# One stage of a gated-attention, expert and mixer kernel: tile order, hosted projections, sigmoids and the causal mask

## The diff under test

The tiles run as chunks 0 and 1 of both batches, then chunks 2 to 5 of batch 0, then those of batch 1. Batch 0's projections are placed into the turns 6 to 12, the first two attention blocks (`att`) into the turns 13 and 14. The causal mask of tiles 2 and later is a select on GpSimd, one turn ahead, instead of a matmul. All sigmoids are taken before the first exponential, and half of the output gates' loads move to the SyncE queue behind the first tile's. The gates' later parts are prepared a turn earlier, and the layout in memory follows (`xT` is by tile, `sig` lies in the region of `xT`).

```diff
-        tail = {NT - 1: v0[0:1], NT: v0[1:3] + [k0], NT + 1: [v0[3], k1, q0], NT + 2: [q1] + v0[4:]}
-        seq = [(t % B) * CHUNKS + t // B for t in range(NT)]
-        NS = NT - B
+        EARLY_V = {CHUNKS + c: v0[c] for c in range(CHUNKS)}
+        EARLY_QK = {NT - 4: k0, NT - 3: q0, NT - 1: k1, NT: q1}
+        seq = [b * CHUNKS + c for c in range(2) for b in range(B)]
+        seq += [b * CHUNKS + c for b in range(B) for c in range(2, CHUNKS)]
+        def prev(t):
+            return seq.index(seq[t] - 1)
+        def keeps(t):
+            return chunk(t) < CHUNKS - 1
...
         for t in range(NT + 3):
             if t < NT:
                 order.append(("scores", t))
             if B < t + 1 < NT:
                 order.append(("egrow", t + 1))
+            if t in EARLY_V:
+                order.append(EARLY_V[t])
             if 1 <= t <= NT:
                 order.append(("cell", t - 1))
-                if t - 1 < NS:
+                if t in EARLY_QK:
+                    order.append(EARLY_QK[t])
+                if keeps(t - 1):
                     order.append(("state", t - 1))
...
-            order += tail.get(t, [])
+            if t > NT:
+                order.append(("att", t - NT - 1))
...
-        OG_ORDER = [0, 3, 1, 4, 2, 5]
-        OG_EARLY = 2
+        OG_ORDER = [0, 3, 1, 2, 4, 5]
+        OG_ACT = 3
...
-        CHAIN_A = {0: 2, 3: 3}
-        CHAIN_B = {1: 2, 4: 3}
-        FIRST_CUT = {1: 2, 4: 3}
-        SECOND_CUT = {2: 2, 5: 3}
-        first_at = {3 + 2 * j: j for j in range(N_FIRST)}
+        CHAIN_A = {0: 2, 2: 3}
+        CHAIN_B = {1: 2, 3: 3}
+        FIRST_CUT = {1: 2, 3: 3}
+        SECOND_CUT = {2: 2, 4: 3}
+        first_at = {2: 0, 3: 1, 5: 2, 7: 3}
...
# SyncE
                 load_kv(t)
+                if t == 0:
+                    for r in OG_ORDER[OG_ACT:]:
+                        og_load(sp, r)
...
# GpSimd, in turn t
-                if B <= t < NS:
-                    after_read(pool, ("state", t - B))
-                    after_read(pool, ("state", t - 2))
-                    nc.gpsimd.tensor_tensor(by_pair(ctmp[t % 2]), by_pair(cst[(t - B) % RC]),
+                if t >= B and keeps(t):
+                    after_read(pool, ("state", prev(t)))
+                    nc.gpsimd.tensor_tensor(by_pair(ctmp[t % 2]), by_pair(cst[state_at(prev(t))]),
...
+                if B <= t + 1 < NT:
+                    after_read(pool, ("expo", t + 1))
+                    nc.gpsimd.affine_select(out=dec[(t + 1) % 2][:, :, :], in_=dec[(t + 1) % 2][:, :, :],
+                                            compare_op=ALU.is_ge, fill=0.0, base=0, pattern=[[0, H], [1, P]],
+                                            channel_multiplier=-1).then_inc(masked, 1)
                 if t in first_at:
-                    pool.wait_ge(decayed, t - B + 1)
+                    pool.wait_ge(masked, t - B + 2)
                     piece_lo(first_at[t])
...
# ScalarE
             for b in range(B):
                 if b:
-                    sigmoids(OG_ORDER[:OG_EARLY])
-                    nc.scalar.activation(warm[:, 2:3], warm[:, 1:2], ACT.Exp)
+                    sigmoids(OG_ORDER[:OG_ACT])
...
+            sigmoids(OG_ORDER[OG_ACT:])
+            nc.scalar.activation(warm[:, 2:3], warm[:, 1:2], ACT.Exp)
...
-                if t == SIG_AT:
-                    sigmoids(OG_ORDER[OG_EARLY:])
...
# VectorE, numerators(t)
-                after_read(dve, ("expo", t))
-                if t >= 2:
+                if t >= B:
+                    dve.wait_ge(masked, t - B + 1)
                     after_pe(dve, ("cell", t - 2))
+                else:
+                    after_read(dve, ("expo", t))
...
# TensorE, cell(t) and expo(t)
-                    after_read(pe, ("state", t - B))
+                    after_read(pe, ("state", prev(t)))
...
-                    nc.tensor.matmul(ps[:, bank], causal_b[:, :], ident_b[:, :].unsqueeze(1).to_broadcast([P, PAIRS, P]),
-                                     start=False, stop=False, skip_group_check=True)
+                    if t < B:
+                        nc.tensor.matmul(ps[:, bank], causal_b[:, :], ident_b[:, :].unsqueeze(1).to_broadcast([P, PAIRS, P]),
+                                         start=False, stop=False, skip_group_check=True)
```

More of the change, by code:

```diff
@@ L132, in mlstm_moe_mixer @@
         GR = 3 * BH
+        X2_AT = sizes[0] - 2 * 4 * NT * D
+        QK_AT = X2_AT - 2 * 4 * 3 * S
         main.at(0)
@@ L139, in mlstm_moe_mixer @@
             vone.append(main(f"vone{r}", [P, VW]))
-            if r == RA - 2:
-                EARLY = main.pos
         selx = tok_reg("selx", [P, BH * P], BF16)
@@ L146, in mlstm_moe_mixer @@
         gc_parts = tok_reg("gc_parts", [P, 2, S], BF16)
-        sig = main("sig", [P, NT, D])
         dec = [main(f"dec{r}", [P, H, P]) for r in range(2)]
@@ L151, in mlstm_moe_mixer, with state_at @@
         qg = [main(f"qg{r}", [P, PAIRS, P]) for r in range(2)]
+        assert main.pos <= main.base + QK_AT
+        main.at(X2_AT)
         eg = [main(f"eg{r}", [P, PAIRS, P]) for r in range(2)]
         RC = 2 * B
+        def state_at(t):
+            return 2 * (seq[t] // CHUNKS) + chunk(t) % 2
         cst = [main(f"cst{r}", [P, CW]) for r in range(RC)]
@@ L163, in mlstm_moe_mixer @@
         keep = keep_flat[:, :].rearrange("p (c t) -> p c t", c=CHUNKS)
+        x_reg.at(4 * NT * KC * P)
+        sig_all = x_reg("sig", [P, NT, KC * P])
         x_reg.at(0)
-        xT = [x_reg(nm, [P, KC, TOK], F32R) for nm in ("xT_hi", "xT_lo")]
+        xT = [x_reg(nm, [P, NT, KC, P], F32R) for nm in ("xT_hi", "xT_lo")]
         w_reg.at(0)
@@ L170, in mlstm_moe_mixer @@
         w_out_s = [wo_reg(nm, [P, EPAIRS, D], F32R) for nm in ("w_out_hi", "w_out_lo")]
-        main.at(0)
+        main.at(QK_AT)
         qs, ks = [], []
         for x in range(E):
+            if x == 2:
+                assert main.pos <= main.base + X2_AT
+                main.at(0)
             qs.append(main(f"qs{x}", [P, S], F32R))
             ks.append(main(f"ks{x}", [P, 2, S], F32R))
-            if x == 1:
-                assert main.pos <= EARLY
         ve = [w_reg(f"ve{b}", [P, CHUNKS, E * EH]) for b in range(B - 1)] + [main("ve_last", [P, CHUNKS, E * EH])]
@@ L186, in mlstm_moe_mixer @@
         y_last = [[main(f"y_{nm}{r}", [P, 2, P], F32R) for nm in ("hi", "lo")] for r in range(2)]
-        X2_AT = sizes[0] - 2 * 4 * NT * D
-        assert main.pos <= main.base + X2_AT, main.pos - main.base - X2_AT
+        assert main.pos <= main.base + QK_AT, main.pos - main.base - QK_AT
         main.at(X2_AT)
@@ L263, in mlstm_moe_mixer, with chunk, n_keep, n_decay @@
         v0 = v_steps(0)
-        tail = {NT - 1: v0[0:1], NT: v0[1:3] + [k0], NT + 1: [v0[3], k1, q0], NT + 2: [q1] + v0[4:]}
-        TAIL_LIST = [key for t in tail for key in tail[t]]
-        seq = [(t % B) * CHUNKS + t // B for t in range(NT)]
-        NS = NT - B
+        EARLY_V = {CHUNKS + c: v0[c] for c in range(CHUNKS)}
+        EARLY_QK = {NT - 4: k0, NT - 3: q0, NT - 1: k1, NT: q1}
+        seq = [b * CHUNKS + c for c in range(2) for b in range(B)]
+        seq += [b * CHUNKS + c for b in range(B) for c in range(2, CHUNKS)]
+        def chunk(t):
+            return seq[t] % CHUNKS
+        def prev(t):
+            return seq.index(seq[t] - 1)
+        def keeps(t):
+            return chunk(t) < CHUNKS - 1
+        def n_keep(t):
+            return sum(keeps(i) for i in range(t + 1))
+        def n_decay(t):
+            return sum(keeps(i) and chunk(i) > 0 for i in range(t + 1))
+        NS = n_keep(NT - 1)
         order = [("expo", 0)]
@@ L330, in x2_after @@
             return pair_rows(w) if units[2 * w][1] == EPAIRS - 1 else ()
-        order += [("att", 0), ("att", 1)]
         for u_ in range(NU + 3):
@@ L368, in mlstm_moe_mixer @@
             kind = key[0]
-            if kind == "att" or key in TAIL_LIST:
+            if kind == "att":
                 take(key, ("S0", "S1"))
+            elif key in EARLY_V.values():
+                take(key, ("S1",))
+            elif key in EARLY_QK.values():
+                take(key, ("S0",))
             elif kind == "scores":
@@ L441, in mlstm_moe_mixer @@
         qg_ok = sem("qg_ok")
+        masked = sem("masked")
         vw_ok = sem("vw_ok")
@@ L486, in mlstm_moe_mixer @@
             piece_at.setdefault(XT_LAST + 1 + (j - N_TOK) * (NU + 2 - XT_LAST) // (NPIECE - N_TOK), []).append(j)
-        SIG_AT = 2
         GATE_PARTS = [(0, P), (P, 2 * P), (2 * P, 4 * P), (4 * P, S)]
-        CHAIN_A = {0: 2, 3: 3}
-        CHAIN_B = {1: 2, 4: 3}
-        FIRST_CUT = {1: 2, 4: 3}
-        SECOND_CUT = {2: 2, 5: 3}
-        first_at = {3 + 2 * j: j for j in range(N_FIRST)}
+        CHAIN_A = {0: 2, 2: 3}
[3 more added lines that the diff above has]
+        first_at = {2: 0, 3: 1, 5: 2, 7: 3}
         sp_pieces = [[]] + [list(range(N_FIRST + RW * f, N_FIRST + RW * (f + 1))) for f in range(3)]
@@ L510, in early_free, with sig @@
```

(112 more changed lines are left out.)

2 lines of the change are left out of this document (removed).

## What the kernel has to compute

```python
# q, k, v, o_gate: [B=2, H=8, S=768, D=40]; gates: [B, H, S]
for t in range(S):
    m_new = np.maximum(f_gate[:, :, t] + m, i_gate[:, :, t])
    f_stab = np.exp(f_gate[:, :, t] + m - m_new)
    i_stab = np.exp(i_gate[:, :, t] - m_new)
    m = m_new
    C = f_stab[:, :, None, None] * C + i_stab[:, :, None, None] * np.einsum('bhd,bhe->bhde', vt, kt)
    n = f_stab[:, :, None] * n + i_stab[:, :, None] * kt
    h_tilde = np.einsum('bhde,bhe->bhd', C, qt)
    denom = np.maximum(np.abs(np.einsum('bhd,bhd->bh', n, qt)[:, :, None]), 1.0)
    y[:, :, t] = 1.0 / (1.0 + np.exp(-o_gate[:, :, t])) * h_tilde / denom
...
q = x @ wq[e]   # second layer, for each expert e; k and v alike
```

## Where the time went without the edit

| | us |
|---|---|
| median of 3 runs (lowest, highest) | 386.39 (385.67, 386.73) |
| profiled execution: its time / its span | 387.18 / 385.3 |
| busy: TensorE matmul / VectorE / ScalarE / GpSimd | 355.7 / 207.4 / 168.4 / 68.1 |
| busy within 60 to 80 us: TensorE / VectorE / ScalarE / GpSimd | 19.32 / 15.09 / 10.42 / 10.41 |
| busy within 80 to 100 us: TensorE / VectorE / ScalarE / GpSimd | 17.10 / 12.40 / 10.30 / 0.84 |
| granted TensorE clock (1.00 is full): 20 to 40 / 40 to 60 / 60 to 80 us | 0.91 / 0.83 / 1.00 |
| start of the decay exponential of the tiles 4 / 5 / 6 / 7 / 8 / 9 / 10 / 11 | 33.81 / 39.41 / 50.88 / 56.48 / 63.31 / 68.91 / 74.51 / 80.11 |
| GpSimd: one query multiply (10 of them) / one weight remainder of 772 columns | 1.27 / 1.83 |

### Its profile

One profiled execution on the slowest core, in us unless ns is written; L12 is line 12 of the kernel. 1 busy time (PEld: TensorE's weight loads), 2 busy tenths in 40 slices (PEclk: granted clock), 3 DMA queues, 4 the chain that ended last, 5 costly groups with the idle time before them and its releaser, 6 DMA issues. The chain is left out here.

```text
span 385.3 us, 7526 instructions
## 1 busy us (share of the span) xinstructions
PE 355.7 (92%) x2920; PEld 308.3 (80%) x2920; DVE 207.4 (54%) x439; ACT 168.4 (44%) x377; POOL 68.1 (18%) x79
## 2 busy tenths in 40 slices
PE   8979699998788999999977988999999999999996
PEld 3668577787676988988855878979899899899896
DVE  4976968765479778687887543641121321132122
ACT  7377364544467677476666433431111111111110
POOL 4353545430001111000543340000000000000000
PEclk9998799999999999999998999999999999999999
DMA  7962335300604133030342110000000100010001
GB/s 220 269 203 70 110 111 141 106 2 1 165 0 125 43 75 91 2 74 10 84 111 73 43 62 0 2 1 3 0 2 0 68 2 0 2 68 2 0 0 70
DMA packets 12067, 23.19 MB, mean 60 GB/s; under 512 B 1504, under 2 KB 8416, under 8 KB 12032
## 3 DMA queue, kind: packets, MB, share of 16 engines
q1 hardware_dynamic: 10832, 19.22, 17.7%
q10 hardware_dynamic: 864, 1.97, 1.7%
q0 software_dynamic: 336, 1.51, 1.4%
HBM read 17.59 MB, written 1.97 MB: 51 GB/s over the span
## 5 line engine op out<-in xcount | busy, mean ns | idle before, releaser
L1572 PE MATMUL psS<-w_ch_hi,rT_lo 128*128 128x320 f32 x144 | 44.5, 309 | 0.0
L1572 PE MATMUL psS<-w_ch_lo,rT_hi 128*128 128x320 f32 x144 | 44.4, 309 | 0.0
L1572 PE MATMUL psS<-w_ch_hi,rT_hi 128*128 128x320 f32 x144 | 44.3, 308 | 0.0
L1271 DVE SCALAR_TENSOR_TENSOR rT_lo<-psB,rT_hi 128x512 fp32r<-128x512 f32 x18 | 12.5, 692 | 49.1 <-ACT rT_hi L908 49.1
L1271 DVE SCALAR_TENSOR_TENSOR rT_lo<-psBcell,rT_hi 128x512 fp32r<-128x512 f32 x18 | 12.5, 692 | 47.3 <-ACT rT_hi L908 47.3
L822 ACT ACTIVATE pr<-psS,negmax 128x768 f32<-128x768 f32 (+5 forms) x48 | 30.1, 638 | 12.7 <-issue 8.7
L908 ACT ACTIVATE rT_hi<-psBcell 128x512 fp32r<-128x512 f32 x18 | 10.8, 599 | 52.1 <-PE psBcell L1282 52.1
L908 ACT ACTIVATE rT_hi<-psB 128x512 fp32r<-128x512 f32 x18 | 10.8, 599 | 50.6 <-PE psB L1282 50.6
L1282 PE MATMUL psS<-ks,qs 128*128 128x512 f32 (+3 forms) x128 | 30.1, 361 | 0.0
L1141 DVE TENSOR_REDUCE negmax<-psS 128x1 f32<-128x768 f32 (+5 forms) x48 | 27.5, 616 | 4.2 <-PE psS L1467 4.2
L1572 PEld LDWEIGHTS psS<-w_ch_hi,rT_hi 128*128 128x128 f32 x144 | 27.0, 188 | 1.3
(11 more groups left out here) (305 smaller groups left out, 910.9 us busy)
## 6 DMA issues: line engine op xcount, KB each, us to landing
kq<-in_k_q SPq DMA_DIRECT2D x24, 160.0 KB
ks<-ks SPq DMA_DIRECT2D x8, 384.0 KB, 4.3
vone<-in_v SPq DMA_DIRECT2D x12, 164.0 KB
sig<-in_og ACTq DMA_DIRECT2D x6, 320.0 KB, 7.4
knat<-in_kn SPq DMA_DIRECT2D x12, 160.0 KB
raw<-in_w_ch SPq DMA_DIRECT2D x6, 320.0 KB, 2.9
out_x<-fin SPq DMA_DIRECT2D x12, 160.0 KB, 1.9
raw<-in_w_tok SPq DMA_DIRECT2D x4, 384.0 KB, 4.1
```

Of the source, the lines that this page charges most:

```text
L1271: nc.vector.scalar_tensor_tensor(rT[t % RR][1][:, :], ps[:, :], 0.0, as_f32(rT[t % RR][0][:, :]), ALU.max, ALU.subtract).then_inc(free(key ...
L1572: last = nc.tensor.matmul(ps[:, 512 * (a % 2):512 * (a % 2) + D], lw, rw, start=(m == 0 and j == 0), stop=(m == CM - 1 and j == 2))
```

## Measured

New time over old: 1.0516, so slower.

The changed kernel takes 406.48 us (405.15 to 407.99, 4 runs) beside 386.56 us before: ratio 1.0516, 95% interval 1.0466 to 1.0566. It is slower by 19.9 us, where 9 us faster was forecast. The profiled execution took 405.15 us with a span of 403.4 us; before, the span was 385.3 us.

A forecast was written before the change was run, and what follows sets the result against it. It took TensorE to run back to back through the first stage, then a tail of projections waiting for copies. Terms: -12.7 + 8.5 - 4.3 - 3 - 3 + 2.5 + 3 = -9 us, giving 377.5 us, range 372 to 383.5.

The forecast's parts named there:

- The tail goes from 25.7 to 13 us.: Last decay exponential to first row maximum: moving batch 0's projections out removes the waiting, -12.7 us.
- What lies in turns 6 to 10 costs 8.5 us.: First stage: projections hosted in these turns still cost their matmuls, +8.5 us; about 11.5 us of matmuls are hosted in all.
- The mask matmuls save 4.3 us.: First stage, TensorE: ten tiles lose two mask matmuls each, which start 0.22 us apart, -4.3 us in all.
- GpSimd adds 3 us.: Turns 2 to 5: a select of about 1.0 us per tile holds GpSimd up to about 6.2 us a turn, +3 us.
- Sigmoids and gate parts.: First stage: mid-stage sigmoid visit gone, -3 us; earlier gate work at 39.4 us, -3 us; sigmoids before first exponential, +2.5 us.
- TensorE run back to back through the first stage: First stage before the change: a steady turn of one tile takes 5.6 us of matmuls with no gap.
- The way to the other side: Loop through GpSimd and VectorE over 7 us a turn: ten turns at +1.7 us give 394 us; slower 0.08.

## Afterwards

### Why the prediction was wrong

The kernel became slower by 19.9 us. The main cause is hosting batch 0's projections in the turns of the first stage: with them back in the tail, and with them the first two attention blocks and the order of ScalarE's and VectorE's last turn, the kernel takes 391.7 us, 14.8 us less. The second is the mask on GpSimd: with it alone back on TensorE the kernel takes 399.0 us, 7.5 us less. With both back it takes 386.1 us, which is the time before the change.

- **"The tail goes from 25.7 to 13 us."** This is the step that failed. The tail is the time from the last decay exponential to the first row maximum, and I took its waits for something that the projections cause and that would go with them. Before the change TensorE stood for only 4.4 of those 25.7 us, so 13 us needed the hosted matmuls (8.5 us) and nearly all of the standing to go. To the first row maximum it fell to 20.6 us, but mostly because the first two attention blocks were placed earlier. To the third block's, from which on all versions go alike, pass 30.5 us with all ten projections in the tail and 29.6 us with three. In the tail left with three, TensorE's busy time fell by only 3.2 us (24.95 to 21.76), at a granted clock that averaged 0.77 instead of 1.00, and its standing grew from 5.5 to 7.9 us. The two longest waits there, 2.8 and 3.6 us, were for a normalised and a padded tile. They stood on VectorE and ScalarE in line behind instructions of the last hosted projection and of the first softmax: with only these two queue orders altered the tail is 25.0 us, and the time 401.4 us. That the rest is the chain of copies, transposes and normalisations of the last tiles is argued and not shown.

- **"What lies in turns 6 to 10 costs 8.5 us."** The matmuls were priced rightly: a value projection holds TensorE for 1.14 us (67.79 to 68.93) and a key/query projection for 1.51 us (77.92 to 79.43), so five and two of them make 8.7 us. But the five turns grew by 15.6 us against the same kernel with projections in the tail (41.4 and 25.8 us): TensorE was busy for 10.6 us more and stood for 5.0 us more. A hosted value projection reads a transposed tile whose last part VectorE writes at the very end of its turn, and it stands ahead of the cell's matmuls, which so wait with it. The changed kernel shows this wait four times, 4.5 us, three of them in these five turns, and 1.3 us for a weight. Putting the value projections one turn later, with no other edit, takes the kernel to 396.7 us. Hosting and the shorter tail together were to win 4.2 us (12.7 less 8.5); they cost 14.7 us (15.6 less 0.9), and this is 18.9 of the 28.9 us between forecast and result.

- **"The mask matmuls save 4.3 us."** In quiet turns that was about right: with the projections in the tail and the select in place a turn takes 5.17 us (77.55 to 82.72), 0.43 less than the 5.60 us before. But with the projections in the tail the select won only 1.8 us from the seventh to the twelfth exponential, and lost 7.4 us from the first to the seventh, in one turn that also prepares the gates.

- **"GpSimd adds 3 us."** The term was of the right kind, but too small, since I counted GpSimd's own time (the select takes 1.09 us; 1.0 was forecast) and not what it does to VectorE. Beside long runs of GpSimd, VectorE's instructions with two inputs in SBUF stood still: where the scan and two products that prepare the gates take 2.3 us with the mask on TensorE, they took 6.2 us, the scan alone 2.86 instead of 0.73. The product of scores and decays, one input of which is in PSUM, kept its 1.22 us beside a GpSimd instruction of 1.83 us. The Trainium skill says that a VectorE instruction with two SBUF inputs contends with a GpSimd instruction that reads SBUF, and that one with at most one SBUF input, outside the modes that use both ports, does not (SBUF — State Buffer, "Who interferes with whom"); these rows agree. TensorE then stood 6.25 us, its granted clock averaged 0.66 from 30 to 40 us, and one turn took 12.67 us where it takes 6.56 us with the mask on TensorE. The select is not the only source of such stalls: a product of the normalisation, 0.49 us when GpSimd is idle, took 5.47 us with the selects and still 4.00 us without any, beside GpSimd's gate work. And taking out the one select in the middle of the long run won nothing (406.9 us), so how the 7.5 us spread over the ten selects stays open.

- **Sigmoids and gate parts.** Each of these terms nearly held. The first exponential starts 3.0 us later (2.5 forecast). With mask and projections as before, the turn that held the sigmoids takes 6.56 instead of 8.74 us (3 us less forecast), and the two turns behind it 14.6 instead of 17.1 (3 us less forecast). But in sum the tile order, the sigmoids and the gates leave the time where it was, 386.1 us: the 3.4 us won up to the twelfth exponential are for the most part given back behind it (2.1 us), which no term had foreseen. Nor did TensorE run back to back through the first stage before the change, as the forecast began: from 40 to 50 us it was busy for 6.64 us.

- **The way to the other side.** The time did end there, at 406 rather than 394 us, but not by that way. I named a loop of state, decay, select and numerators of over 7 us a turn. That loop is complete in the version with projections in the tail, and its quiet turns take 5.17 us.

### What to carry to other kernels

Before moving work out of a stretch full of waits, ask what ends each wait: if something else sets them, the work costs its full time at the new place (8.1 us for 7.6 us of matmuls even where no wait came with it) and gives little back at the old one (0.9 us here). Where hosted work reads what another engine writes last in its turn, place it at least a turn later, and look at the in-order queues on each engine for what stands behind it. Price an instruction on GpSimd also by the VectorE instructions with two SBUF inputs that fall beside it, above all where GpSimd already runs without a gap.

### What the runs showed of the hardware

A VectorE product with two SBUF inputs that began at 48.03 us ended at 53.50, just after GpSimd's unbroken run of six instructions (46.97 to 53.15 us): it got no turn between two of them. That is not so every time: in the version with one select less the same product ended after 2.09 us (46.36 to 48.45), though GpSimd went on without a gap from 45.72 to 52.18 us.

A lighter stretch can take almost as long: with seven projections less in the tail, 8.7 us of matmuls, TensorE's busy time there fell by only 3.2 us (24.95 to 21.76), while the granted clock fell from 1.00 to 0.77.

From 30 to 40 us the granted clock was at its lower level for part of the time behind gaps in TensorE's work of 6.25 us and of 3.89 us, and averaged 0.66 in both; with the mask on TensorE, where the longest gap in that turn was 1.2 us, it stayed at 1.00 in that window.
